# Carrying the phase between chunks by a matmul on TensorE instead of a DMA of one row

## The edit

The DMA of the phase row, `phase_base` and its semaphore go. The chunk adds the constant 0.25 to every row, with a `tensor_scalar`. The last row of the chunk before is added inside the phase sums: `thw` rows 96 to 127 are split into a high part (`carry_hi`, a copy by ScalarE, rounded) and the rest (`carry_lo`, a subtraction by VectorE), kept in rows 96 to 127 of `Dn`, which the decays don't use; two more matmuls per chunk, with 32 rows of a matrix `last_row` that is one in its last row and zero elsewhere, add them to the bank of the phase sums. Sine and cosine have their fixed places again. `v_sb` has three slots in place of two, and its load follows directly behind that of `qk_sb`.

```diff
--- before.py
+++ after.py
@@ -67,10 +67,11 @@
     same = s // BLK == t // BLK
     ps, pt, mid = s % BLK, t % BLK, BLK // 2
     run_sum = s <= t
+    last_row = (s == CH - 1) & (t >= 0)
     around_mid = (same & (pt >= mid) & (ps >= mid) & (ps <= pt)) * 1.0 \
         - (same & (pt < mid) & (ps > pt) & (ps < mid)) * 1.0
     suffix = s > t
-    f = [x.astype(np.float32) for x in (np.eye(CH), run_sum, around_mid, suffix, span_table())]
+    f = [x.astype(np.float32) for x in (np.eye(CH), run_sum, last_row, around_mid, suffix, span_table())]
     mats = np.concatenate(f, axis=1)
 
     half = np.arange(CH) % HALF
@@ -100,7 +101,7 @@
     UPB = S // UT
     W = 2 * D
     KR = W
-    VS = 2
+    CARRY = CH - 32
     assert H == 8 and D == 48 and UPB == 2 and DM % P == 0 and F1 % P == 0 and F2 % P == 0
 
 
@@ -126,8 +127,8 @@
 
         ident = sbuf(top, "ident", [P, P])[:, :]
         sums_in, sums_r = overlaid(top, "sums", [P, mats.shape[1] - P])
-        run_sum, around_mid, suffix = (sums_r[:, i * P:(i + 1) * P] for i in range(3))
-        spans = sums_r[:, 3 * P:3 * P + ND]
+        run_sum, last_row, around_mid, suffix = (sums_r[:, i * P:(i + 1) * P] for i in range(4))
+        spans = sums_r[:, 4 * P:4 * P + ND]
 
 
 
@@ -142,15 +143,14 @@
 
         names = """sq absre sign msq0 msq lnm einv mag tcorr ucl dsum lnrho lnd invd ratio atan th0 theta
             pTheta pF pE pD kk thw absw sinw trig expF expG expE expD qF kG kE Qn Kn En
-            lrhi lrlo thhi thlo r32
+            lrhi lrlo thhi thlo cyhi cylo r32
             pQT pKT pDT QTev KTev DTev p0 sc8 m0 p8 sc16 m8 p16 sc32 m16 p32 sc64 c32
             p64 scF c64 pY yev pS sdec sadd"""
         ev = {n: sem("s_" + n) for n in names.split()}
         s_const = sem("s_const")
         s_gate = sem("s_gate")
         s_qk = sem("s_qk")
-        s_v = [sem(f"s_v{i}") for i in range(VS)]
-        s_carry = sem("s_carry")
+        s_v = [sem(f"s_v{i}") for i in range(CPU)]
         s_xst = sem("s_xst")
         s_init = sem("s_init")
         s_tiny = sem("s_tiny")
@@ -175,9 +175,8 @@
         gates_sb, qk_sb = A("gates_sb", [P, 2, HD]), A("qk_sb", [P, 2, HD])
         re_sb, im_sb = gates_sb[:, 0, :], gates_sb[:, 1, :]
         q_sb, k_sb = qk_sb[:, 0, :], qk_sb[:, 1, :]
-        v_sb = A("v_sb", [P, VS, HD])
+        v_sb = A("v_sb", [P, CPU, HD])
         t1, t2, t3, t4, t6, thw = (A(n, [P, HD]) for n in ("t1", "t2", "t3", "t4", "t6", "thw"))
-        phase_base = A("phase_base", [P, HD])
 
 
         t5, lnrho_hi = overlaid(att, "t5", [P, HD])
@@ -187,7 +186,8 @@
         trig = A("trig", [P, H, 2, D])
         fF, fG, fE = A("fF", [P, HD]), A("fG", [P, HD]), A("fE", [P, HD])
         Qn, Kn, En = A("Qn", [P, H, W]), A("Kn", [P, H, W]), A("En", [P, H, W])
-        Dn = A("Dn", [P, H, W])
+        Dn, carry_rows = overlaid(att, "Dn", [P, H, W])
+        carry_hi, carry_lo = (carry_rows[CARRY:P, 4 * i:4 * i + 4, :].rearrange("p h w -> p (h w)") for i in range(2))
         QT0, KT0 = A("QT0", [KR, H, CH]), A("KT0", [KR, H, CH])
         QA, QB = A("QA", [KR, H, HALF]), A("QB", [KR, H, HALF])
         KA, KB = A("KA", [KR, H, CH]), A("KB", [KR, H, CH])
@@ -195,7 +195,7 @@
         AT = A("AT", [P, H, CH])
         St = A("St", [KR, H, D])
         keep = A("keep", [KR, 1])
-        half_pi, minus_half_pi, tiny = (A(n, [P, 1]) for n in ("half_pi", "minus_half_pi", "tiny"))
+        half_pi, tiny = A("half_pi", [P, 1]), A("tiny", [P, 1])
         yT = A("yT", [P, H // 2, CH])
 
 
@@ -339,21 +339,13 @@
                 for i in range(2):
                     sp.dma_start(gates_sb[:, i, :], gates[b, j * CH:(j + 1) * CH, i, :]).then_inc(s_gate, 16)
 
-            def load_qk(b, j, n):
+            def load_qkv(b, j, slot, n, slot_used):
                 sp.wait_ge(ev["kG"], n - 1)
                 sp.wait_ge(ev["kE"], n - 1)
                 sp.dma_start(qk_sb[:, :, :], qk[b, j * CH:(j + 1) * CH, :, :]).then_inc(s_qk, 16)
-
-            def load_v(b, j, n):
-                sp.wait_ge(ev["pS"], max(n - VS, 0))
-                sp.dma_start(v_sb[:, (n - 1) % VS, :], v[b, j * CH:(j + 1) * CH, :])\
-                    .then_inc(s_v[(n - 1) % VS], 16)
-
-            def carry_phase(n):
-
-                sp.wait_ge(ev["thw"], n)
-                sp.wait_ge(ev["theta"], n)
-                sp.dma_start(phase_base[0:1, :], thw[P - 1:P, :]).then_inc(s_carry, 16)
+                if slot_used:
+                    sp.wait_ge(ev["pS"], n - CPU)
+                sp.dma_start(v_sb[:, slot, :], v[b, j * CH:(j + 1) * CH, :]).then_inc(s_v[slot], 16)
 
             def store(c, n):
                 sp.wait_ge(ev["yev"], n)
@@ -374,8 +366,7 @@
             sp.dma_start(sums_in[:, :], mats[:, P:]).then_inc(s_const, 16)
             sp.dma_start(ident, mats[:, 0:P]).then_inc(s_const, 16)
             sp.dma_start(yT[:, 0, :], masks).then_inc(s_const, 16)
-            load_qk(0, 0, 1)
-            load_v(0, 0, 1)
+            load_qkv(0, 0, 0, 1, False)
             def weight1(i):
                 src, hi, lo, dims = PIECES1[i]
                 sp.wait_ge(s_wlo, max(i - 1, 0))
@@ -383,11 +374,9 @@
 
             weight1(0)
             load_gates(0, 1, 2)
-            load_qk(0, 1, 2)
-            load_v(0, 1, 2)
+            load_qkv(0, 1, 1, 2, False)
             weight1(1)
             weight1(2)
-            carry_phase(1)
 
             def unit(u, b_next, half, has_tail=True, has_head=True, has_next=True):
 
@@ -403,12 +392,8 @@
                     if has_tail and ci == 0:
                         mlp1_store(u - 2)
                     if has_next or ci == 0:
-                        load_qk(b, ahead % (2 * CPU), n + 2)
-                    if has_next or ci < CPU - 2:
-                        carry_phase(n + 1)
+                        load_qkv(b, ahead % (2 * CPU), (ci + 2) % CPU, n + 2, has_head or ci >= 1)
                     store(c, n)
-                    if has_next or ci == 0:
-                        load_v(b, ahead % (2 * CPU), n + 2)
                     if not has_head:
                         for i in IN_CHUNK[ci + 1]:
                             weight1(i)
@@ -461,12 +446,10 @@
         @block.gpsimd
         def _(pool):
             pool.memset(tiny[:, :], 1e-30).then_inc(s_tiny, 1)
-            pool.memset(phase_base[:, :], 0.25).then_inc(s_init, 1)
             for x in (AT, St, KA, KB):
                 pool.memset(x[:, :, :], 0.0).then_inc(s_init, 1)
             pool.memset(keep[:, :], 1.0).then_inc(s_init, 1)
             pool.memset(half_pi[:, :], math.pi / 2).then_inc(s_init, 1)
-            pool.memset(minus_half_pi[:, :], -math.pi / 2).then_inc(s_init, 1)
 
             def high_low(base, j):
 
@@ -573,15 +556,12 @@
 
                 act.wait_ge(ev["thw"], n)
                 act.activation(t7[:, :], thw[:, :], ACT.Abs).then_inc(ev["absw"], 1)
+                act.activation(carry_hi, thw[CARRY:P, :], ACT.Copy).then_inc(ev["cyhi"], 1)
                 act.wait_ge(ev["Kn"], n - 1)
                 act.wait_ge(ev["En"], n - 1)
-                quarter = (n - 1) % 4
-                odd, s_sign = quarter % 2, 1.0 if quarter in (0, 3) else -1.0
-                act.activation(trig[:, :, 1 - odd, :], hd3(thw), ACT.Sin, scale=s_sign * TWO_PI)\
-                    .then_inc(ev["sinw"], 1)
+                act.activation(trig[:, :, 1, :], hd3(thw), ACT.Sin, scale=TWO_PI).then_inc(ev["sinw"], 1)
                 act.wait_ge(ev["absw"], n)
-                c_sign, shift = (1.0, half_pi) if quarter < 2 else (-1.0, minus_half_pi)
-                act.activation(trig[:, :, odd, :], hd3(t7), ACT.Sin, scale=-c_sign * TWO_PI, bias=shift[:, :])\
+                act.activation(trig[:, :, 0, :], hd3(t7), ACT.Sin, scale=-TWO_PI, bias=half_pi[:, :])\
                     .then_inc(ev["trig"], 1)
 
             def evac_Q(n):
@@ -737,7 +717,7 @@
             high_gates(1)
             inverse(1)
             decays(1)
-            act.wait_ge(s_init, 8)
+            act.wait_ge(s_init, 6)
             block_decays(1)
             signs(1)
             angle(1)
@@ -863,18 +843,22 @@
                     .then_inc(ev["th0"], 1)
                 dve.wait_ge(ev["th0"], n)
                 dve.wait_ge(ev["pTheta"], n - 1)
-                dve.wait_ge(s_carry, 16 * (n - 1))
-                dve.scalar_tensor_tensor(theta[:, :], t2[:, :], 1.0 / math.pi, phase_base[:, :], ALU.mult, ALU.add)\
-                    .then_inc(ev["theta"], 1)
+                dve.tensor_scalar(theta[:, :], t2[:, :], 1.0 / math.pi, 0.25, ALU.mult, ALU.add).then_inc(ev["theta"], 1)
 
             def wrap(n):
 
                 dve.wait_ge(ev["pTheta"], n)
                 dve.tensor_scalar(t6[:, :], NAT(0), -1.0, MAGIC, ALU.mult, ALU.add).then_inc(ev["kk"], 1)
                 dve.wait_ge(ev["kk"], n)
+                dve.wait_ge(ev["cyhi"], n - 1)
                 dve.wait_ge(ev["sinw"], n - 1)
                 dve.scalar_tensor_tensor(thw[:, :], t6[:, :], MAGIC, NAT(0), ALU.subtract, ALU.add)\
```

(37 more changed lines are left out.)

## What the kernel has to compute

```python
def _attn_ref(q, k, v, a_re, a_im):
    B, H, S, D = q.shape
    mag = np.sqrt(a_re * a_re + a_im * a_im)
    scale = np.minimum(mag, 0.999) / (mag + 1e-06)
    a_re_n, a_im_n = (a_re * scale, a_im * scale)
...
    for t in range(S):
        ar, ai = (a_re_n[:, :, t, :, None], a_im_n[:, :, t, :, None])
        new_re = ar * S_re - ai * S_im
        new_im = ar * S_im + ai * S_re
        kv = np.einsum('bhd,bhe->bhde', k[:, :, t], v[:, :, t])
        S_re, S_im = (new_re + kv, new_im)
        y[:, :, t] = np.einsum('bhd,bhde->bhe', q[:, :, t], S_re)

def _moe_ref(x, w_in, w_out):
    r = np.maximum(x @ w_in, 0.0)
    return (r * r) @ w_out

def _moe2_ref(x, w_gate, w_val, w_out):
    g = x @ w_gate
    return (g / (1.0 + np.exp(-g)) * (x @ w_val)) @ w_out
```

## Where the time went without the edit

| | before |
|---|---|
| median of 3 runs | 1250.42 us |
| time of the profiled execution | 1250.42 us, its span 1248.4 us |
| granted TensorE clock, mean | 0.98 |
| TensorE busy (matmuls) | 1171.6 us, 94% |
| VectorE, ScalarE, GpSimd busy | 691.9, 674.3, 242.0 us |
| TensorE idle in 0:50, 50:80, 80:200 us | 28.7, 11.5, 16.6 us |
| TensorE idle in 200:400, 400:600 us | 3.8, 3.4 us |
| chain of waits, by engine | PE 68%, DVE 13%, ACT 12%, issue 5%, DMA 0% |
| DMA of the phase row | 23 times, 2.9 us to landing (median) |

### Its profile

One profiled execution on the slowest core, in us unless ns is written; L12 is line 12 of the kernel. 1 busy time (PEld: TensorE's weight loads), 2 busy tenths in 40 slices (PEclk: granted clock), 3 DMA queues, 4 the chain that ended last, 5 costly groups with the idle time before them and its releaser, 6 DMA issues.

```text
span 1248.4 us, 27248 instructions
## 1 busy us (share of the span) xinstructions
PE 1171.6 (94%) x11112; PEld 1117.2 (89%) x11112; DVE 691.9 (55%) x1130; ACT 674.3 (54%) x1321; POOL 242.0 (19%) x269
## 2 busy tenths in 40 slices
PE   2666999999999999999999989999999999999998
PEld 1555998999999999989989979999999999999997
DVE  4899778787787787787787402342232222222222
ACT  5777777777777777777776324522122222222221
POOL 1001333323433323333433334000000000000000
PEclk9878999999999999999999979999999999999999
DMA  4322111212111122111121022400010101010000
GB/s 141 123 91 71 39 40 59 78 48 76 39 59 58 40 59 63 48 58 59 39 59 52 26 91 76 140 20 20 19 39 1 39 1 39 1 39 19 1 20 19
DMA packets 42890, 62.71 MB, mean 50 GB/s; under 512 B 3856, under 2 KB 38544, under 8 KB 42384
## 3 DMA queue, kind: packets, MB, share of 16 engines
q1 hardware_dynamic: 42768, 60.98, 15.7%
HBM read 46.77 MB, written 14.16 MB: 49 GB/s over the span
## 4 chain that ended last, share of the span: by engine, by line
PE 68%; DVE 13%; ACT 12%; issue 5%; DMA 0%; DVEq 0%; ACTq 0%; SPq 0%
PE bank L1359 8%; PE bank L1360 8%; PE bank L1361 8%; PE bank L1378 4%; PE bank L1382 4%; PE bank L1380 4%; PE bank L1276 4%; PE bank L1278 4%; PE bank L1277 4%; PE bank L1289 3%; PE bank L1293 3%; PE bank L1291 3%; PE bank L1210 3%; ACT L517 2%; PE bank L1200 2%
## 5 line engine op out<-in xcount | busy, mean ns | idle before, releaser
L1097 DVE TENSOR_TENSOR prod<-bank,silu 128x384 f32<-128x384 f32 x96 | 53.5, 557 | 285.2 <-PE bank L1361 269.2
L475 POOL CAST ghi<-rg 128x384 fp32r<-128x384 f32 x128 | 92.2, 720 | 530.5 <-ACT rg L654 530.5
L771 ACT ACTIVATE silu<-bank 128x384 f32<-128x384 f32 x84 | 41.5, 493 | 280.9 <-PE bank L1361 280.9
L477 POOL TENSOR_TENSOR glo<-rg,ghi 128x384 fp32r<-128x384 f32 x128 | 146.0, 1141 | 10.2
L1276 PE MATMUL bank<-xhi,win_hi 128*128 128x384 f32 x384 | 134.7, 351 | 7.5 <-DVE xlo L1004 3.8
L1289 PE MATMUL bank<-ghi,wout_hi 128*128 128x384 f32 x384 | 131.3, 342 | 0.0
L1278 PE MATMUL bank<-xhi,win_lo 128*128 128x384 f32 x384 | 130.6, 340 | 0.0
L1277 PE MATMUL bank<-xlo,win_hi 128*128 128x384 f32 x384 | 130.4, 340 | 0.0
L1293 PE MATMUL bank<-ghi,wout_lo 128*128 128x384 f32 x384 | 129.0, 336 | 0.0
L1291 PE MATMUL bank<-glo,wout_hi 128*128 128x384 f32 x384 | 128.7, 335 | 0.0
L651 ACT ACTIVATE rg<-bank 128x384 f32<-128x384 f32 x128 | 62.2, 486 | 69.6 <-PE bank L1278 68.7
(11 more groups left out here) (158 smaller groups left out, 2936.5 us busy)
## 6 DMA issues: line engine op xcount, KB each, us to landing
gates_sb<-in_gates SPq DMA_DIRECT2D x48, 192.0 KB, 2.4
qk_sb<-in_qk SPq DMA_DIRECT2D x24, 384.0 KB, 3.1
v_sb<-in_v SPq DMA_DIRECT2D x24, 192.0 KB, 2.6
xT_scratch<-yT SPq DMA_DIRECT2D x48, 96.0 KB, 2.1
xin<-xT_scratch SPq DMA_DIRECT2D x8, 576.0 KB, 4.1
y1T_scratch<-y1s SPq DMA_DIRECT2D x8, 576.0 KB, 3.5
x<-y1T_scratch SPq DMA_DIRECT2D x8, 576.0 KB, 4.0
out<-o_sb SPq DMA_DIRECT2D x8, 576.0 KB, 3.0
```

Of the source, the lines that this page charges most:

```text
L477: pool.tensor_tensor(glo[:, j % GR, :], rg[:, j % 2, :], ghi[:, j % GR, :].bitcast(F32), ALU.subtract)\
```

## A guess before measuring

The prediction took TensorE to set the pace where the change acts (busy 196.6 of 200 us). It summed 1250.4 + 8 + 5 - 3 + 1 = 1261.4, leaned slightly lower to 1261 us, and expected between 1255 and 1267.

## Timing with the edit

Slower: a run takes 1.0% more time than it did.

The changed kernel takes 1260.55 us (median of 5 runs, 1260.29 to 1263.93) against 1249.23 us (median of 5, 1245.63 to 1252.03): 11.3 us more, ratio 1.010 with a 95% interval of 1.0084 to 1.0116 (the ratio is not the quotient of the two medians, which is 1.009). The time lies 0.5 us from the forecast of 1261.

What follows compares the result with a forecast made beforehand.

Steps and rivals of the forecast that it cites:

- What is added to TensorE is paid in full, 8 us: Phase sums on TensorE, the busiest engine: two added matmuls of 384 columns in 23 of 24 chunks cost 8 us.
- Two matmuls 0.175 us apart: Added matmuls on TensorE: 32 rows contracted, all 384 columns streamed, so 46 x 0.175 = 8 us.
- ScalarE: 0.2 to 0.3 us for about 20 chunks, 5 us: ScalarE's added 0.5 us pass, ahead of the transposed queries' evacuation where TensorE already waits: counted in part, 5 us.
- VectorE's subtraction costs nothing: VectorE's added subtraction, about 0.55 us, falls into slack behind the state update and costs nothing.
- 3 us come back from the shorter phase instruction: Phase instruction without its second tensor, 0.56 to 0.36 us: most of TensorE's wait returns, with the loop's tail 3 us.
- The first three chunks, 1 us: Serial chain without MLP work at the start: longer phase sums and the copy, less savings, add about 1 us.

## Review

### Why the prediction had the right time, and from the wrong terms

**The main cause.** The change makes the kernel 11.3 us slower (ratio 1.010, interval 1.0084 to 1.0116) because ScalarE's new copy of the last 32 phase rows lies on the path that sets the pace of the chunks. With this copy alone added to the kernel before, it took 1264.14 us against 1250.16, and from chunk 8 to 24 each chunk was 0.68 us longer; the copy widened the distance from the absolute value to the sine on ScalarE from 0.42 to 1.08 us. Two strands run side by side in a chunk, from ScalarE's first copy of the scores to its evacuation of the transposed queries: ScalarE's passes, and TensorE's matmuls, which contain the two new ones. In all seven kernels compared with the one before, the change of the chunk's length follows the change of this stretch within 0.04 us. The matmuls are the shorter of the two additions, but not by much: with them in place, and the copy and VectorE's subtraction left out after the first chunk, each chunk was still 0.27 us longer than before and the kernel took 1260.41 us against 1250.99. So the copy sets the pace of the changed kernel, and taking it away without the matmuls won nothing measurable back. The pace accounts for 8.5 of the 12.4 us between the two profiled executions; 5.6 us are lost by chunk 8, and these are only in part explained (below).

**"What is added to TensorE is paid in full, 8 us."** This step failed. From 400 to 600 us TensorE was busy 98% of the time, but before the change it also waited for ScalarE about once in every chunk (11 times for 4.0 us in 300 us). Such a small wait at the end of its sequence is a sign that the other strand is the longer one. Without the two carry matmuls, but with the copy, the chunks were exactly as long (0.53 us above before, as with them), and the kernel took 1262.28 us; TensorE's waits for ScalarE rose from 2.9 to 9.2 us in 300 us. In chunks 8 to 24 the matmuls cost nothing once the copy is there. Where the copy is gone too they cost 0.42 us per chunk (+0.27 with them, -0.15 without, both against before), less than the 0.74 us by which they lengthen TensorE's sequence.

**Two matmuls 0.175 us apart.** Also mis-sized, though it did not matter for the sum: they lengthened TensorE's sequence by 0.74 us and not by 0.35. Matmuls on 32 rows between such on 128 rows start 0.27 us apart; with all 128 rows contracted they started 0.17 us apart again. The Trainium skill, page "TensorE: Matmul & The Clock Gate", says under "Step-by-step: what each phase is for" that weights are loaded ahead of the running matmul where the row groups do not conflict or a background buffer takes them. The trace agrees that the load ahead is what goes missing: at 337.72 us the first weights on 128 rows after the change back are loaded at the start of their own matmul, while those of the second matmul on 32 rows were loaded 0.17 us ahead of theirs (337.29 and 337.46).

**"ScalarE: 0.2 to 0.3 us for about 20 chunks, 5 us."** The place was right, and the wait that pointed to it. The size was wrong: the copy moved what follows it by 0.67 us, and all of it counted. In the kernel with neither the carry matmuls nor the passes after the first chunk, each chunk was 0.68 us shorter than without the matmuls alone, and the kernel took 1247.11 in place of 1262.28 us. There was nothing to discount, because TensorE already waited at that point: the slack was TensorE's and not ScalarE's. On the duration, the Trainium skill, page "ScalarE: Activation LUTs", under "What ACT_TABLE_LOAD costs", gives 186 ns plus 0.833 ns per column for a pass with immediate scale and bias, which makes an estimate of 506 ns for 384 columns. The trace agrees: the absolute value over 128 rows took 507 ns before and 510 ns after (medians), and the copy over 32 rows 520 ns.

**"VectorE's subtraction costs nothing."** Right from chunk 8 on: with the subtraction in every chunk, and neither matmuls nor copy, the chunks were as short as without it (0.16 and 0.15 us under before), and its time came out of VectorE's wait for the block decays, 20.3 us without and 12.4 us with it in 300 us. For the start this is not shown: in one execution each, the kernel with the subtraction reached chunk 8 2.2 us later, and the whole kernel had ratios to the one before of 0.9997 with it (0.9977 to 1.0017) and 0.9972 without (0.9955 to 0.9988).

**"3 us come back from the shorter phase instruction."** About right: it takes 0.36 in place of 0.56 us, TensorE's wait for its result is gone, and without matmuls and passes the kernel took 1247.11 us, 0.28% under before (0.9955 to 0.9988), with chunks 0.15 us shorter. But in chunks 8 to 24 the gain came by ScalarE, which waited less for the wrapped phases. Its waits from 250 to 550 us, before, and then without matmuls and passes, differ by about 0.15 us per chunk:

```profile
ACT t L512 <- DVE thw L876: 2.3, 6, 0.5
```

```profile
ACT t L495 <- DVE thw L856: 0.8, 3, 0.3
```

In the changed kernel it is already inside the 0.53 us per chunk: 0.67 - 0.15 = 0.52.

**"The first three chunks, 1 us."** Too small. The wrapped phases of the third chunk came 2.7 us later than before, those of the fourth 4.2 us, and those of the eighth 5.6 us. At the fourth chunk the changed kernel without the carry matmuls was 1.5 us behind, the one with the matmuls and without the passes 2.3 us, the one with neither 0.4 us: in these single executions, ahead of the MLP work, the two additions about add up. Besides, TensorE ran for longer at the lower of its two clock levels (1.2 and 2.4 GHz). Busy times from 50 to 125 us, before and then after; the column after the five engines is the granted clock:

```profile
50.00:125.00 75.00, 48.33 (x775) 40.52 (x771) 71.54 (x114) 60.68 (x109) 3.29 (x4) 0.80 0.33 99
```

```profile
50.00:125.00 75.00, 54.29 (x729) 46.11 (x730) 70.03 (x113) 60.05 (x103) 0.00 (x0) 0.69 0.31 94
```

How the 5.6 us divide between longer work and slower clock stays open: each variant has its own pattern of the clock there, in one profiled execution each. At chunk 8 the copy alone on the kernel before gave 5.3 us, the changed kernel without the matmuls 3.1 us, with the matmuls and without the passes 6.3 us, with neither -1.7 us.

**The sum in the two traces.** 5.6 us to chunk 8, 16 x 0.53 = 8.5 us to chunk 24, 0.7 us in the last chunk, and 2.4 us back between the attention and the second MLP, together 12.4 us, the difference of the spans (1260.8 and 1248.4 us). The 2.4 us belong with the clock: around the idle time there TensorE stayed at the lower level for longer before the change. Busy times from 720 to 760 us, before and then after:

```profile
720.00:760.00 40.00, 34.87 (x171) 33.54 (x170) 3.23 (x2) 14.02 (x26) 13.86 (x19) 0.83 0.26 89
```

```profile
720.00:760.00 40.00, 34.64 (x284) 32.16 (x283) 3.85 (x5) 13.56 (x27) 12.58 (x18) 0.91 0.27 89
```

The other kernels fit this. From chunk 24 to the end of the span, those with a granted clock of 0.83 in this stretch, as before the change, lost between 0.0 and 0.8 us against it; the one with 0.87 gained 0.7 us, the two with 0.91 (the changed kernel is one) 1.7 and 2.0 us, and the one with 0.96 gained 3.3 us. Such stretches may be part of why single runs of one kernel lie some microseconds apart; that was not tested by itself.

The forecast of 1261 us was met because two errors cancelled: 8 us for matmuls that cost nothing in chunks 8 to 24, against 5 us for a copy that cost 0.67 us in every chunk, and 1 us for a start that had lost 5.6 us by chunk 8. That the number was met is luck.

### What to carry to other kernels

An engine that is busy 98% of the time need not be the one that sets the pace. If it still waits a little for the same engine in every round, the other strand can be the longer one: here work added there counted in full (0.67 us added, 0.68 us paid), and of work added to the busy engine about the length of that wait was free (0.74 us added, 0.42 us paid, where it had waited 0.4 us per round). Take one addition away at a time and both together: where neither alone helps and both do, look for two parallel strands. Then both have to be shortened, and the distance of the rounds tells more than the table of waits.

### What the hardware showed beside this

Two matmuls on 32 rows between matmuls on 128 rows cost TensorE 0.74 us where two on 128 rows cost 0.35 us. A pass of ScalarE over 32 rows takes as long as one over 128 rows (the rounding copies `Dn_r<-thw` and `t_r<-theta`, 520 and 523 ns), and put between two passes of another form it moved the next one by 0.67 us.
